# First tile: the quotient's last product on GpSimd one step later, and five weight remainders on VectorE ahead of step 0

**Profiler page.** One profiled execution on the slowest core, in us unless ns is written; L12 is line 12 of the kernel. 1 busy time (PEld: TensorE's weight loads), 2 busy tenths in 40 slices (PEclk: granted clock), 3 DMA queues, 4 the chain that ended last, 5 costly groups with the idle time before them and its releaser, 6 DMA issues.

```text
span 1127.2 us, 12082 instructions
## 1 busy us (share of the span) xinstructions
PE 1061.3 (94%) x4608; PEld 875.0 (78%) x4608; DVE 978.2 (87%) x821; ACT 886.3 (79%) x894; POOL 241.8 (21%) x105
## 2 busy tenths in 40 slices
PE   3667899999999999999999999999999999999998
PEld 2555788788888888888888888888888888888776
DVE  5998999899999999899899989989989989878622
ACT  4766888878878888888888788888878887787654
POOL 1322432212122221212122121212222121221000
PEclk9887999999999999999999999999999999999999
DMA  9100001000001000001001000000000000000000
GB/s 322 46 11 27 1 9 30 17 10 28 19 10 28 19 10 29 1 19 38 1 19 37 1 19 20 19 19 19 19 19 19 19 19 1 1 19 1 1 19 19
DMA packets 16600, 27.83 MB, mean 25 GB/s; under 512 B 1184, under 2 KB 6048, under 8 KB 16544
## 3 DMA queue, kind: packets, MB, share of 16 engines
q1 hardware_dynamic: 15856, 25.80, 7.2%
q10 hardware_dynamic: 688, 1.28, 0.3%
HBM read 20.84 MB, written 6.23 MB: 24 GB/s over the span
## 4 chain that ended last, share of the span: by engine, by line
PE 69%; DVE 19%; issue 6%; ACT 5%; DMA 0%; DVEq 0%; ACTq 0%
PE h L198 35%; PE y L198 34%; DVE p_sb L426 3%; DVE lin_sb L423 3%; DVE p_sb L438 3%; DVE g_hi L434 3%; DVE q_sb L436 2%; DVE gate_sb L392 2%; DVE g_lo L440 2%; ACT q_sb L331 1%; ACT relu_sb L323 1%; ACT relu_sb L319 1%; DVE x_lo L416 1%; ACT lin_sb L329 0%; DVE hid_sb L398 0%
## 5 line engine op out<-in xcount | busy, mean ns | idle before, releaser
L511 POOL TENSOR_TENSOR g_lo<-relu_sb,g_hi 128x1024 fp32r<-128x1024 f32 (+1 forms) x85 | 203.4, 2393 | 716.2 <-ACT q_sb L331 696.8
L198 PE MATMUL y<-g_hi,wout_hi 128*128 128x512 f32 (+1 forms) x768 | 302.7, 394 | 33.1 <-DVE g_lo L440 25.6
L198 PE MATMUL h<-x_hi,win_hi 128*128 128x512 f32 (+1 forms) x768 | 302.6, 394 | 29.7 <-DVE x_lo L462 16.3
L198 PE MATMUL h<-x_lo,win_hi 128*128 128x512 f32 (+1 forms) x768 | 301.1, 392 | 0.0
L198 PE MATMUL h<-x_hi,win_lo 128*128 128x512 f32 (+1 forms) x768 | 300.9, 392 | 0.0
L198 PE MATMUL y<-g_lo,wout_hi 128*128 128x512 f32 (+1 forms) x768 | 300.1, 391 | 0.0
L198 PE MATMUL y<-g_hi,wout_lo 128*128 128x512 f32 (+1 forms) x768 | 299.9, 391 | 0.0
L319 ACT ACTIVATE relu_sb<-h 128x1024 f32<-128x1024 f32 (+1 forms) x96 | 97.9, 1019 | 162.3 <-PE h L198 150.2
L198 PEld LDWEIGHTS y<-g_hi,wout_hi 128*128 128x128 f32 x768 | 145.7, 190 | 71.3 <-issue 25.2
L198 PEld LDWEIGHTS h<-x_hi,win_hi 128*128 128x128 f32 x768 | 146.9, 191 | 61.9 <-issue 16.3
L423 DVE TENSOR_TENSOR lin_sb<-lin_sb,h 128x1024 f32<-128x1024 f32 (+1 forms) x96 | 115.8, 1206 | 78.7 <-ACT q_sb L331 78.7
(11 more groups left out here) (36 smaller groups left out, 933.6 us busy)
## 6 DMA issues: line engine op xcount, KB each, us to landing
gate_sb<-f_logit_dram SPq DMA_DIRECT2D x22, 256.0 KB, 2.7
hid_sb<-x_dram SPq DMA_DIRECT2D x11, 512.0 KB, 3.7
out_dram<-y_sb SPq DMA_DIRECT2D x10, 512.0 KB, 2.8
wout_raw<-moe_w_out_dram SPq DMA_DIRECT2D x8, 512.0 KB, 10.5
win_raw<-moe_w_in_dram SPq DMA_DIRECT2D x6, 512.0 KB, 9.6
win_raw<-moe_w_in_dram ACTq DMA_DIRECT2D x2, 512.0 KB, 6.9
out_dram<-y_sb SPq DMA_DIRECT2D x2, 256.0 KB, 2.0
hid_sb<-x_dram SPq DMA_DIRECT2D x1, 448.0 KB, 7.1
```

Of the source, the lines that this page charges most:

```text
L198: last = nc.tensor.matmul(dst, w[wi], m[mi], start=start and i == 0, stop=stop and i == 2)
L511: nc.gpsimd.tensor_tensor(lo, act2, hi.bitcast(F32), ALU.subtract).then_inc(g2lo_done, 1)
```

**Timings so far.**

| | before |
|---|---|
| median time | 1129.07 us |
| profiled execution, its own time | 1129.25 us |
| its span | 1127.2 us |
| TensorE matmul busy | 1061.3 us (94%) |
| VectorE busy | 978.2 us (87%) |
| ScalarE busy | 886.3 us (79%) |
| GpSimd busy | 241.8 us (21%) |
| 30 to 40 us: TensorE / VectorE busy, granted clock | 3.46 / 9.90 us, 0.66 |
| 80 to 90 us: TensorE / VectorE busy, granted clock | 7.31 / 9.86 us, 0.53 |
| 120 to 140 us: TensorE / VectorE busy, granted clock | 18.95 / 18.08 us, 1.00 |
| one GpSimd remainder, 128x1024 | 2393 ns |

**Computes.**

```python
f = lower_bound + (1 - lower_bound) * sigmoid(f_logit)
for t in range(S):
    h = f[:, t] * h + (1 - f[:, t]) * x[:, t]
    y[:, t] = h
h = y @ w_in                                   # layer 1
P = a[0] + a[1]*h + a[2]*h**2 + a[3]*h**3
Q = 1 + abs(b[0])*abs(h) + abs(b[1])*h**2
x2 = (P / (Q + 1e-6)) @ w_out
g = np.maximum(x2 @ w2_in, 0)**2               # layer 2
out = g @ w2_out
```

**Change tried.** For the first tile (n < 8) the quotient on VectorE ends with its third operation, whose result goes to `relu_sb`; the product with `r` is done by GpSimd in its step n+2, after the Abs of step n+2. `r_sb` gets a second buffer, and the down products of tile 0 run 3 steps behind the up products instead of 2 (down products 6 and 7 both follow up product 9). The remainders of weight pieces 1 to 5 are taken by VectorE before step 0, and ScalarE rounds pieces 1 to 6 before step 0. GpSimd takes pieces 0, 6 and 7 in its first steps and 8 to 15 in steps 8 to 15.

```diff
         lin_sb = sb("lin_sb", [P, GC, TOK])
         p_sb = sb("p_sb", [P, 2, GC, TOK])
         q_sb = sb("q_sb", [P, 2, GC, TOK])
-        r_sb = sb("r_sb", [P, GC, TOK])
+        r_sb = sb("r_sb", [P, 2, GC, TOK])
         relu_sb = sb("relu_sb", [P, GC, TOK])
         gate_sb = sb("gate_sb", [P, KD, TOK])
         hid_sb = sb("hid_sb", [P, KD, TOK])
...
         coef_in, coef_ready = sem("coef_in"), sem("coef_ready")
         f_loaded, x_loaded = [sem(f"f_loaded{k}") for k in range(KD)], sem("x_loaded")
         w_loaded = [sem(f"w_loaded{i}") for i in range(4 * WQ)]
-        w_hi, w_lo = sem("w_hi"), sem("w_lo")
+        w_hi, w_lo, w_lo_early = sem("w_hi"), sem("w_lo"), sem("w_lo_early")
         y_stored = sem("y_stored")
         up1_done, down1_done, up2_done, down2_done = (sem(k) for k in ("up1_done", "down1_done", "up2_done", "down2_done"))
...
         lin_done, abs_done, cubic_done, signed_done, num_done = (sem(k) for k in ("lin_done", "abs_done", "cubic_done", "signed_done", "num_done"))
         q_done, ln_done, recip_done = sem("q_done"), sem("ln_done"), sem("recip_done")
+
+        g1lo_first = sem("g1lo_first")
         g1hi_done, back_done, rest_done, g1lo_done = (sem(k) for k in ("g1hi_done", "back_done", "rest_done", "g1lo_done"))
         x2hi_ready, x2lo_ready = sem("x2hi_ready"), sem("x2lo_ready")
...
         def h1_of(n):
             return h2 if n < STEPS and n % 2 else h1
+
+        def g1lo_wait(eng, n):
+
+            if n < STEPS:
+                need(eng, g1lo_first, n + 1)
+            else:
+                eng.wait_ge(g1lo_done, n + 1 - STEPS)
         def g2_wait(eng, m):
             if m >= LAST:
...
         use_lag = [0, LAG_DOWN1, LAG_UP2, LAG_DOWN2]
         pieces = sorted(((w, q) for w in range(4) for q in range(WQ)),
                         key=lambda p: (use_lag[p[0]] + p[1] * STEPS // WQ, p))
+
+
+        EARLY = range(1, 6)
+
+        def split_wait(eng, c):
+            if c in EARLY:
+                eng.wait_ge(w_lo_early, c)
+            else:
+                eng.wait_ge(w_lo, c + 1 if c < 1 else c + 1 - len(EARLY))
         def piece_of(c):
...
             def weight_wait(w, n):
                 if n < STEPS:
-                    pe.wait_ge(w_lo, pieces.index((w, n * WQ // STEPS)) + 1)
+                    split_wait(pe, pieces.index((w, n * WQ // STEPS)))
             def up1(n):
                 t, s = divmod(n, STEPS)
...
                 weight_wait(1, n)
                 if s == 0:
                     need(pe, x2lo_ready, t)
-                pe.wait_ge(g1lo_done, n + 1)
+                g1lo_wait(pe, n)
                 down(y1, wout[0][:2], g1, s, n % 2, width(t)).then_inc(down1_done, 1)
             def up2(m):
...
             for n in range(GROUPS + LAG_DOWN2):
                 order = ((up1, 0), (down2, LAG_DOWN2), (down1, LAG_DOWN1), (up2, LAG_UP2))
+                if n <= STEPS:
+                    order = ((up1, 0), (down1, LAG_DOWN1 + 1))
+                if n == STEPS + 1:
+                    order = ((up1, 0), (down1, LAG_DOWN1 + 1), (down1, LAG_DOWN1))
                 if n > GROUPS:
                     order = ((down1, LAG_DOWN1), (up2, LAG_UP2), (down2, LAG_DOWN2))
                 for stage, lag in order:
...
                 act.activation(q_sb[:, n % 2, :, 0:wide(n)], h, ACT.Abs, scale=b1).then_inc(abs_done, 1)
             def reciprocal(n):
-                q, r = q_sb[:, n % 2, :, 0:wide(n)], r_sb[:, :, 0:wide(n)]
+                q, r = (z[:, n % 2, :, 0:wide(n)] for z in (q_sb, r_sb))
                 act.wait_ge(signed_done, n + 1)
                 act.activation(q, q, ACT.Abs).then_inc(q_done, 1)
                 act.wait_ge(q_done, n + 1)
-                need(act, g1lo_done, n)
+                g1lo_wait(act, n - 2)
                 act.activation(r, q, ACT.Ln, bias=q_one).then_inc(ln_done, 1)
                 act.wait_ge(ln_done, n + 1)
                 act.activation(r, r, ACT.Exp, scale=-1.0).then_inc(recip_done, 1)
...
             act.wait_ge(coef_ready, 1)
             for k in range(KD):
                 affine_gate(0, k)
+                if k == 0:
+                    round_piece(1)
             for k in range(KD):
                 act.wait_ge(scanned, k + 1)
                 act.activation(x1[0][:, k, 0:HEAD], hid_sb[:, k, 0:HEAD], ACT.Copy).then_inc(x1hi_first[k], 1)
-            round_piece(1)
+            for c in range(2, EARLY.stop + 1):
+                round_piece(c)
             for n in range(GROUPS + LAG_DOWN2 + STEPS):
                 t, s = divmod(n, STEPS)
...
                     x1_round(t + 1)
                 if layer1(n - 1) and n < GROUPS:
                     reciprocal(n - 1)
-                if n + 2 < len(pieces):
-                    round_piece(n + 2)
+                if n == 0 or STEPS <= n + 1 < len(pieces):
+                    round_piece(n + 1 if n else STEPS - 1)
                 if n == 0:
                     exp_gate(1, 0)
                 if s == 1 and t + 1 < TILES:
...
                 nc.vector.scalar_tensor_tensor(out=p, in0=lin, scalar=a_coef[1], in1=h, op0=ALU.add, op1=ALU.mult).then_inc(num_done, 1)
             def quotient(n):
-                p, q, hi, lo = (z[:, n % 2, :, 0:wide(n)] for z in (p_sb, q_sb, g1[0], g1[1]))
-                r = r_sb[:, :, 0:wide(n)]
+                p, q, r, hi, lo = (z[:, n % 2, :, 0:wide(n)] for z in (p_sb, q_sb, r_sb, g1[0], g1[1]))
                 dve.wait_ge(recip_done, n + 1)
                 dve.wait_ge(num_done, n + 1)
                 need(dve, down1_done, n - 1)
...
                 dve.wait_ge(g1hi_done, n + 1)
                 nc.vector.scalar_tensor_tensor(out=q, in0=q, scalar=Q_ONE, in1=hi.bitcast(F32), op0=ALU.add, op1=ALU.mult).then_inc(back_done, 1)
                 dve.wait_ge(back_done, n + 1)
+                if n < STEPS:
+                    need(dve, g1lo_first, n)
+                    nc.vector.scalar_tensor_tensor(out=relu_sb[:, :, 0:HEAD], in0=p, scalar=a_coef[0], in1=q,
+                                                   op0=ALU.add, op1=ALU.subtract).then_inc(rest_done, 1)
+                    return
                 nc.vector.scalar_tensor_tensor(out=p, in0=p, scalar=a_coef[0], in1=q, op0=ALU.add, op1=ALU.subtract).then_inc(rest_done, 1)
                 dve.wait_ge(rest_done, n + 1)
                 nc.vector.tensor_tensor(lo, p, r, ALU.mult).then_inc(g1lo_done, 1)
...
                 last = nc.vector.tensor_tensor(x1[1][:, k, 0:HEAD], hid_sb[:, k, 0:HEAD], x1[0][:, k, 0:HEAD].bitcast(F32), ALU.subtract)
             last.then_inc(x1lo_ready, 1)
             keep_state(0)
+            for c in EARLY:
+                hi, lo, raw = piece_of(c)[1]
+                dve.wait_ge(w_hi, c + 1)
+                nc.vector.tensor_tensor(lo, raw, hi.bitcast(F32), ALU.subtract).then_inc(w_lo_early, 1)
             for n in range(GROUPS + LAG_DOWN2):
                 t, s = divmod(n, STEPS)
...
                 pool.wait_ge(abs_done, n + 1)
-                need(pool, g1lo_done, n - 1)
+                if n - 2 < STEPS:
+                    need(pool, rest_done, n - 1)
+                else:
+                    g1lo_wait(pool, n - 2)
                 t, s = divmod(n - 1, STEPS)
                 if s in (5, 6) and t + 1 < TILES:
                     pool.wait_ge(scanned, KD * (t + 1) + s - 4)
+                if 0 <= n - 2 < STEPS:
+                    r, hi, lo = (z[:, n % 2, :, 0:HEAD] for z in (r_sb, g1[0], g1[1]))
+                    nc.gpsimd.tensor_tensor(lo, relu_sb[:, :, 0:HEAD], r, ALU.mult).then_inc(g1lo_first, 1)
                 m = n - LAG_RELU
                 if m >= 0:
                     act2, hi, lo = relu_sb[:, :, 0:wide(m)], g2[0][:, m % 2, :, 0:wide(m)], g2[1][:, m % 2, :, 0:wide(m)]
...
                     pool.wait_ge(g2hi_done, m + 1)
                     pool.wait_ge(square_done, m + 1)
                     nc.gpsimd.tensor_tensor(lo, act2, hi.bitcast(F32), ALU.subtract).then_inc(g2lo_done, 1)
-                if n + 1 < len(pieces):
-                    lo_piece(n + 1)
+                if n < 2:
+                    lo_piece(EARLY.stop + n)
+                elif STEPS <= n < len(pieces):
+                    lo_piece(n)
 INPUTS = ("x", "f_logit", "coefs", "moe_w_in", "moe_w_out", "moe2_w_in", "moe2_w_out")
```

**After the run.** New time over old: 0.9953, so close to no change.

The changed kernel takes 1125.14 us (median of ten runs) against 1130.41 us for the kernel before, also the median of ten runs (the first three alone had given the 1129.07 us that the forecast started from): the ratio is 0.9953 with a 95% interval of 0.9945 to 0.9961, or 5.3 us less.

A forecast was written before the change was run, and what follows sets the result against it. TensorE, busy 94% of the span, was taken to bound the full pipeline and VectorE tile 0. Five products, 5.2 us, plus 0.3 us for TensorE's clock, took 1129.07 us to 1123.6 us, range 1120.0 to 1127.3.

The forecast's parts named there:

- the first tile is bound by VectorE: Tile 0, between 30 and 90 us: VectorE busy 9.9 of 10 us, with seven large operations per step.
- The start costs nothing: Before step 0: five remainders need about 6 us on VectorE, which waits 7.0 us there; weight pieces arrive in time.
- Five of the eight products count: Tile 0 quotients: of eight products of about 1.05 us leaving VectorE, five shorten the path, 5.2 us.
- One of the two up products at step 8 and 9 may run at full clock: TensorE, no longer held by a late down product, may save 1.5 us more; counted as 0.3 us.
- The strongest way to the other side: TensorE waits for GpSimd behind up product 9, step 10 slips 3 us, half-clock stretches follow: 1130.5 us; slower 0.05.
- GpSimd's product takes about 2.1 us and the late down products cost little: Tile 0: GpSimd needs about 2.1 us for 896 columns; the next step takes over 7 us, so little is lost.
- Whatever ends tile 0 earlier moves the end by as much: Whole kernel: TensorE bounds the full pipeline, so an earlier end of tile 0 moves the end by about the same.
- the sum of 5.2 us: Tile 0: the five products counted as on the path, out of 8.4 us taken from VectorE in all.

**Why the prediction was right, and where two terms were missing.**

The forecast was 1123.6 us, 5.5 us less than the 1129.07 us of before; measured were 1125.14 us and 5.3 us less than 1130.41. That the two differences agree to 0.2 us is luck in part, as the terms below show. The main cause is the one that was forecast: the first tile is bound by VectorE, and the quotient's last product, 1.05 to 1.09 us, left its steps. Step 8 starts at 88.65 us instead of 94.37. With that product put back on VectorE and everything else left as changed, step 8 started at 94.54 us, which is the clean sign of it. The whole kernel then took 1.0006 times the time of before (0.9996 to 1.0016), against 0.9953 for the change; that gap is wider than the product alone, since one later group of twelve matmuls also ran slower in that trace (5.49 us against 4.36).

Point by point:

- The start costs nothing. Held: five remainders of 1.22 us and the extra roundings fitted into waits, and step 0 began 0.22 us earlier. In the traces of the other kernels it began up to 1.0 us earlier, so this difference is no gain of the change.
- Five of the eight products count. Held: from step 1 to step 7 VectorE gained 1.13, 0, 1.13, 1.13, 1.13 and 1.13 us, 5.65 in all. The forecast named steps 0, 3, 4, 5 and 6 as those that could give their time; step 0 has no quotient, and it is step 1 that gave it, so the count was right and one name was not. Each gave 1.13 us and not 1.05. Behind quotient 1, with no reciprocal or scan to cover it, VectorE waited 1.14 us for ScalarE's Abs. With products 6 and 7 alone put back on VectorE step 8 still began at 89.10 us, 0.45 us later.
- One of the two up products at step 8 and 9 may run at full clock, counted as 0.3 us. Failed: they took 4.66 and 4.46 us, against 4.52 and 4.41 before.
- The strongest way to the other side: TensorE, held by down products 6 and 7, waits for GpSimd and delays step 10 by 3 us. It did not come. TensorE did wait 2.14 us for GpSimd's product ahead of down product 7, and most of that product ran at half clock, but up product 10 still ended at 108.3 us, and VectorE began step 10 at 110.99 without a wait.
- GpSimd's product takes about 2.1 us and the late down products cost little. The duration held, 2.09 us. What was missed is what a longer turn of GpSimd does to VectorE. At step 9 a weight remainder behind the product held VectorE's g_hi for 0.7 us (1.99 us instead of 1.28), and those 0.7 us reached TensorE in full: the lead was 5.67 us at step 9 and 4.96 us at x_lo. This x_lo is the remainder of the first tile's layer 1 output, and down product 8 waits for it because it overwrites the sums that x_lo is read from. The same hold in step 8 (1.82 us instead of 1.15) cost nothing, as VectorE waited 1.14 us for ScalarE behind it. At step 15 the last weight remainder, now a step later than before, held the x_lo of the next tile for 1.15 us (2.37 instead of 1.22) and up product 16 with it. With the later remainders taken a step earlier, that x_lo took 1.22 us again and the loss of 1.0 us was gone. The kernel before already had such places: its g_hi took 2.05 us in step 11 and 2.39 us in step 14 beside a weight remainder. The Trainium skill states this in "SBUF — State Buffer", section "Who interferes with whom": a VectorE instruction with two SBUF inputs contends with a GpSimd instruction that reads SBUF, the ports that they share are an exclusive lock, and the order of issue decides who blocks. The traces agree: the held operations were issued behind GpSimd's and ended 0.95 to 1.1 us after it, and those with one input in PSUM kept their 1.1 us.
- Whatever ends tile 0 earlier moves the end by as much. Failed as stated. From step 9 to step 11 the lead fell from 5.67 us to 3.37. Of these 2.3 us the held g_hi took 0.7, down product 8 took 1.33 (4.36 us behind a wait of 2.83, where before it took 3.03 us behind 2.15), and the up product of layer 2 behind it 0.24. The lead fell to 2.38 us by step 18 through the held x_lo.
- Not in the forecast at all: the second r_sb buffer helps the end of the kernel. Before, the last Ln waited for the product of the step ahead and VectorE stood still for 2.37 us. The kernel before with that buffer alone measured 0.998 (0.9969 to 0.9991), and in the traces the changed kernel won 2.0 us behind its last step.

So the sum of 5.2 us was right for tile 0 (5.7 at step 8). Two unforeseen terms, about 3.3 us lost from step 8 to 18 and about 2.0 us won in the tail, partly cancelled, and left 4.5 us between the two traces. The early remainders are no saving in themselves, but the condition for one: with all weight remainders left on GpSimd behind the product, g_hi was held in seven steps of the first ten, step 8 began at 94.11 us, and the kernel took 1.0001 times the time of before (0.9991 to 1.0011).

What stays open is how much of the 1.9 us at step 11 belongs to the change. The kernel before has 3.03 us for down product 8 in one trace, and the same tile with only the second buffer added has 4.34 us in another, so part of it may be one run against another. What sets the clock there is open too. In the seven traces down product 8 was slower behind a longer wait, from 3.03 us behind 2.15 to 5.49 behind 4.63. But the same up product of layer 2 near the end took 3.0 us in three traces and 4.6 in four, behind the same wait of 2.03 us.

**What to carry to other kernels.**

Before an operation is moved from VectorE to GpSimd, lay GpSimd's whole turn against VectorE's next operations: here it was free while those read PSUM or had one input, and it held the first that read two SBUF tensors. Count an operation taken out of a step only where something else covers the wait that stood behind it, here ScalarE's Abs of 1.0 us. And read a diff for its by-products: the buffer doubled for the first tile also freed a wait at the far end of the kernel, worth 2 us.

**What the runs showed of the hardware.**

- VectorE and GpSimd hold each other: g_hi of 1.15 us stretched to between 1.81 and 2.53 us beside a GpSimd operation that was still running, and one q of 1.09 us, with both inputs in SBUF, stretched to 3.16 when GpSimd's operation (2.63 us instead of 2.4) began just ahead of it. Operations with an input in PSUM kept 1.03 to 1.28 us by their size beside GpSimd in all seven traces, and the reciprocal, with one input, its 1.75.
- TensorE's granted clock decides what the same twelve matmuls of 512 columns cost: 3.0 us where it was full, 5.49 where it was half, and something between where it changed on the way (4.36 for down product 8 of the changed kernel). In the changed kernel it was 1.00 from 111 to 112 us, 0.50 from 113 to 115 and 1.00 from 116 us on; the two levels are 1.2 and 2.4 GHz. The Trainium skill says in "TensorE: Matmul & The Clock Gate", section "What's actually happening", that the clock is set by how busy the array has recently been and that half is the idle state. Down product 8 agrees in direction: it took 3.03 us behind a wait of 2.15, 4.3 behind 2.8 to 3.0, and 5.49 behind 4.3 to 4.6. The length of the wait alone does not foretell it: behind a wait of 2.03 us the same up product took 3.0 us in three traces and 4.6 in four. A product that TensorE reaches earlier may so give part of its gain back; these runs do not show how much.
